# Attention and two expert layers in one kernel: rank products one slot later, scores in a tile of their own, tables inside the branch, half tiles with four score products

**Trace summary.** How to read it: one execution, slowest core, us unless ns; L and a number is a source line. 1 busy time by engine, 2 the same in 40 slices (tenths; PEclk the granted TensorE clock), 3 DMA queues, 4 the chain that set the end, 5 groups by cost and what they waited for, 6 DMA issues and landing times.

```text
span 1031.9 us, 25277 instructions
## 1 busy us (share of the span) xinstructions
PE 983.7 (95%) x6666; PEld 689.4 (67%) x6666; DVE 664.0 (64%) x2715; ACT 341.5 (33%) x1087; POOL 192.0 (19%) x406
## 2 busy tenths in 40 slices
PE   4999999998999999999999998999999999999993
PEld 3888888876656747674767675666757665676771
DVE  6788888855796877687767668545454445435332
ACT  4877777742232232222222222112221212112111
POOL 1122222422121211222121232201110101111011
PEclk9999999999999999999999999999999999999997
DMA  9975668664124515151515150366525245211100
GB/s 176 224 181 146 154 157 239 258 266 115 33 81 163 187 43 188 42 187 42 189 42 193 43 198 26 73 207 207 186 68 173 86 146 180 61 31 41 36 20 13
DMA packets 148576, 131.65 MB, mean 128 GB/s; under 512 B 96204, under 2 KB 121100, under 8 KB 146320
## 3 DMA queue, kind: packets, MB, share of 16 engines
q1 hardware_dynamic: 123136, 51.42, 21.8%
q10 hardware_dynamic: 17376, 57.75, 15.2%
q0 software_dynamic: 7984, 21.56, 6.0%
HBM read 102.52 MB, written 26.92 MB: 125 GB/s over the span
## 4 chain that ended last, share of the span: by engine, by line
PE 52%; issue 23%; DMA 12%; POOL 5%; DVE 4%; POOLq 1%; ACT 1%; SPq 1%; DVEq 0%; ACTq 0%
PE bank L1625 14%; PE bank L1635 13%; DMA bins<-q_in,sidx 10%; PE bank L1519 7%; PE bank L1571 5%; PE bank L1610 4%; PE bank L1747 4%; PE bank L1723 3%; POOL q_in L877 3%; POOL pad_p L820 2%; PE bank L1537 1%; DMA kv<-in_k_dram 1%; PE bank L1731 0%; POOL x_g L656 0%; ACT q_in L1055 0%
## 5 line engine op out<-in xcount | busy, mean ns | idle before, releaser
L1625 PEld LDWEIGHTS bank<-x_gt,w_sb 128*128 128x128 f32 x1856 | 211.9, 193 | 10.5 <-issue 8.1
L1625 PE MATMUL bank<-x_gt,w_sb 128*128 128x128 f32 x1856 | 215.9, 277 | 2.4 <-ACT x_gt L986 2.4
L1635 PE MATMUL bank<-w_sb,h_t 128*128 128x512 f32 x464 | 204.1, 593 | 1.5 <-ACT h_t L1048 1.5
L820 POOL TENSOR_TENSOR pad_p<-zeros 128x1 f32<-128x1 f32 x159 | 36.1, 227 | 763.8 <-DVE y_two L1422 229.3
L1635 PEld LDWEIGHTS bank<-w_sb,h_t 128*128 128x128 f32 x464 | 85.9, 190 | 98.7 <-issue 98.7
L1048 ACT ACTIVATE h_t<-bank 128x256 f32<-128x256 f32 x168 | 61.6, 383 | 248.1 <-PE bank L1625 240.3
L1286 DVE STREAM_TRANSPOSE x_st<-x_g 128x512 f32<-128x512 f32 x66 | 73.1, 1107 | 53.2 <-DMA pay<-bins 42.4
L1625 PEld LDWEIGHTS bank<-x_gt,kv 128*128 128x128 f32 x832 | 94.2, 192 | 5.0 <-issue 3.5
L1625 PE MATMUL bank<-x_gt,kv 128*128 128x128 f32 x832 | 95.8, 276 | 0.6 <-ACT x_gt L986 0.6
L1635 PE MATMUL bank<-kv,h_t 128*128 128x512 f32 x208 | 93.4, 602 | 0.0
L1085 ACT ACTIVATE y_two<-y_two 128x512 f32<-128x512 f32 x32 | 20.2, 630 | 192.1 <-DVE y_two L1422 152.4
(11 more groups left out here) (207 smaller groups left out, 1358.4 us busy)
## 6 DMA issues: line engine op xcount, KB each, us to landing
w_sb<-in_moe_w_dram ACTq DMA_DIRECT2D x18, 2048.0 KB, 11.2
kv<-in_moe_w_dram ACTq DMA_DIRECT2D x8, 2048.0 KB, 11.2
x_g<-bins SPq DMA_DIRECT2D x388, 32.0 KB
w_sb<-in_moe_w_dram SPq DMA_DIRECT2D x4, 2048.0 KB, 15.1
q_in<-in_q_dram SPq DMA_DIRECT2D x24, 256.0 KB, 3.7
kv<-in_k_dram SPq DMA_DIRECT2D x24, 256.0 KB, 4.4
kv<-in_v_dram SPq DMA_DIRECT2D x24, 256.0 KB, 3.5
kv<-in_moe_w_dram SPq DMA_DIRECT2D x2, 2048.0 KB, 16.5
```

What stands on the lines that cost most here:

```text
L820: return nc.gpsimd.tensor_tensor(pad_p[:, at:at + 1], zeros[:, 0:1], zeros[:, 0:1], ALU.add)
L1625: m_ = T.matmul(banks[k][:, f * P:(f + 1) * P], w1[:, c * FF + at:c * FF + at + P], x_gt[:, c, :], start=(c == 0), stop=(c == KC - 1))
L1635: m_ = T.matmul(banks[4][:, :], h_t[:, c, :], w2[:, c * DM:(c + 1) * DM], start=(c == 0), stop=(c == FC - 1))
```

**Starting point.**

| what | value |
|---|---|
| time, median of 3 runs | 1034.08 us (1033.91 to 1035.81) |
| the profiled execution, and its span | 1034.19 us, 1031.9 us |
| TensorE matmul, busy | 983.7 us, 95% of the span |
| VectorE, ScalarE, GpSimd, busy | 664.0 us (64%), 341.5 us (33%), 192.0 us (19%) |
| granted TensorE clock, mean | 0.992 |
| full slot in the first layer, TensorE | 14.5 us from start to start (541.78 to 556.26 us) |
| half slot in the first layer, TensorE | 8.8 us (532.95 to 541.78 us) |
| score product on VectorE, 128x512 with a sum | 0.69 us, eight to a slot |
| scaling of a full result tile | 0.75 us |
| scaling of a half tile, two instructions | 0.68 and 0.52 us |
| first and second expert layer | about 225 to 640 us, about 634 us to the end |

**Reference program.**

```python
def reference(**kwargs):
    x = attention(q, k, v)                    # (4, 8, 768, 64), 8 global columns, a window of 96, ALiBi bias
    x = x.transpose(0, 2, 1, 3).reshape(3072, 512)
    x = moe(x, w_gate, w_output_gate, w1, w2)
    return moe2(x, expert_emb, tau, w1, w2)

def moe(x):                                   # N, D, E, F = 3072, 512, 8, 1024
    logits = x @ w_gate
    e_idx = argmax(logits, axis=1)
    gate_w = softmax(logits)[arange(N), e_idx]
    eom = 1 / (1 + exp(-(x @ w_output_gate)))
    for e in range(8):
        mask = e_idx == e
        out[mask] = gate_w[mask] * eom[mask, e] * (relu(x[mask] @ w1[e]) @ w2[e])
    return out

def moe2(x):
    logits = cosine(x, expert_emb) / tau      # every row against the 8 embeddings
    e_idx = argmax(logits, axis=1)
    for e in range(8):
        mask = e_idx == e
        out[mask] = softmax(logits)[mask, e] * (relu(x[mask] @ w1[e]) @ w2[e])
    return out
```

**Change tried.** The rank products of slot i-1 are issued in slot i, between its two matrix products, and ask for a choice (`hot`) one slot older. `y_rows` moves from ahead of the scaling of a tile into `next_scores`, behind the score products. The scores, the squared norm and the row's number go to a tile `y_pay` of their own, which GpSimd copies into the row buffer. A half tile holds its 64 rows twice, on both halves of the partitions, so that four products of each half replace eight; the embeddings of partitions 64 to 127 are loaded in the other order, in three DMAs. Its scaling and its sum are one instruction. The table of the first layer is computed inside both branches of the `If` on `fast`, ahead of the jump to the common code. The bias tables are made in four parts: the first four heads ahead of the first scores, the rest in the first three steps.

```diff
@@ -875,7 +879,11 @@
                     pool.wait_ge(L.y, i + (1 + FIRST))
                     hold_pool()
                     nc.gpsimd.tensor_copy(y_row[:, 0:DM], y_sb).then_inc(L.yc, 1)
+                    pool.wait_ge(L.row, i + (1 + FIRST))
+                    hold_pool()
+                    nc.gpsimd.tensor_copy(y_row[:, DM:DM + E + 2], y_pay[:, :]).then_inc(L.yp, 1)
                     pool.wait_ge(L.yc, i + (1 + FIRST))
+                    pool.wait_ge(L.yp, i + (1 + FIRST))
                     pool.wait_ge(L.pos, i + (2 + FIRST))
                     hold_pool()
                     nc.gpsimd.indirect_dma_start(
...
@@ -988,7 +996,13 @@
 
             def load_emb():
 
-                act.dma_start(emb, expert_emb.rearrange("e d -> (e d)").partition_broadcast(P)).then_inc(s_emb_ld, 16)
+                half = E // 2
+                act.dma_start(emb[0:UNIT, :], expert_emb.rearrange("e d -> (e d)").partition_broadcast(UNIT))\
+                    .then_inc(s_emb_ld, 16)
+                for at, es in ((0, slice(half, E)), (half * DM, slice(0, half))):
+                    act.dma_start(emb[UNIT:P, at:at + half * DM],
+                                  expert_emb[es, :].rearrange("e d -> (e d)").partition_broadcast(UNIT))\
+                        .then_inc(s_emb_ld, 16)
 
             def first_copy():
 
...
@@ -1073,11 +1087,15 @@
                         act.wait_ge(L.d, i + (1 + FIRST))
                         nc.scalar.activation(d8_out[:, :], d8[:, :], ACT.Exp, accum_out=e_sum[:, :]).then_inc(L.ex, 1)
 
-                def high_sums(i):
-
+                def other_sums(i):
+
+                    act.wait_ge(L.sc, i + (1 + FIRST))
                     act.wait_ge(L.mm2, i + (1 + FIRST))
                     act.wait_ge(L.y, i + FIRST)
-                    nc.scalar.activation(tmp_b[0:UNIT, :], banks[4][UNIT:P, :], ACT.Copy).then_inc(L.yt, 1)
+                    if n == 0:
+                        nc.scalar.activation(tmp_b[UNIT:P, :], banks[4][0:UNIT, :], ACT.Copy, scale=scale[0:UNIT, :])
+                    nc.scalar.activation(tmp_b[0:UNIT, :], banks[4][UNIT:P, :], ACT.Copy,
+                                         scale=scale[UNIT:P, :]).then_inc(L.yt, 1)
 
                 def squares(i):
                     act.wait_ge(L.y, i + (1 + FIRST))
...
@@ -1154,8 +1172,6 @@
             link(V.scalar_tensor_tensor(out=n_f[:, 6:7], in0=ng, scalar=float(GLOBAL_COLS), in1=n_f[:, 6:7],
                                         op0=ALU.is_le, op1=ALU.mult))
             V.tensor_copy(fast_i[:, :], n_f[:, 6:7]).then_inc(s_flag, 1)
-            dve.wait_ge(s_flag, 1)
-            fast = dve.value_load(fast_i[0:1, 0:1], min_val=0, max_val=1)
 
             k0, k1, dist = keep[:, 0, :], keep[:, 1, :], keep[:, 2, :]
             link(V.tensor_scalar(k1, rel_win, 0.0, None, ALU.is_ge))
...
@@ -1182,17 +1198,16 @@
 
 
             scratch = x_t[:, :, :].rearrange("p c t -> p (c t)")
-            bias_table(link, 0, k0, scratch[:, 0:WIN], scratch[:, WIN:], range(H), True)
-
-            for h in range(H):
-                last = V.memset(slope_c[:, h:h + 1], -slopes[h])
-            link(last)
-
-            link(V.tensor_scalar(t_const[:, 0, :], first_row, 1.0 / P, None, ALU.mult))
-            link(V.tensor_copy(g_pre[:, GROUP, :], t_const[:, 0, :]))
-            link(V.tensor_copy(pre1[:, :], t_const[:, 0, :]))
-
-            link(V.memset(taken[:, :], 0.0))
+            few = range(0, H // 2)
+            rest = range(H // 2, H)
+            bias_table(link, 0, k0, scratch[:, 0:WIN], scratch[:, WIN:], few, True)
+
+            def first_counts(link):
+                link(V.tensor_scalar(t_const[:, 0, :], first_row, 1.0 / P, None, ALU.mult))
+                link(V.tensor_copy(g_pre[:, GROUP, :], t_const[:, 0, :]))
+                link(V.tensor_copy(pre1[:, :], t_const[:, 0, :]))
+                link(V.memset(taken[:, :], 0.0))
+
             link_table = Chain(dve, s_table)
 
             def invert_sums(b, j):
...
@@ -1248,10 +1263,14 @@
                             V.tensor_tensor_reduce(neg_s[:, k, i, :], score_banks[i][:, k * WIN:(k + 1) * WIN],
                                                    nbias[:, c, 2 * (2 * half + k) + i, :], 1.0, 3e38, ALU.add, ALU.min,
                                                    neg_m[:, i, at:at + 1]).then_inc(scored, 1)
-                if isinstance(b, int) and b == 0 and u < 2:
-
-                    bias_table(link_table, 1, k1, scratch[:, 0:WIN], scratch[:, WIN:],
-                               (range(0, 4), range(4, H))[u], u == 0)
+                if isinstance(b, int) and b == 0 and u < 3:
+
+                    if u == 0:
+                        bias_table(link_table, 0, k0, scratch[:, 0:WIN], scratch[:, WIN:], rest, False)
+                    else:
+                        bias_table(link_table, 1, k1, scratch[:, 0:WIN], scratch[:, WIN:], (few, rest)[u - 1], u == 1)
+                    if u == 2:
+                        first_counts(link_table)
                 t = u - 1
                 if exists(b, t, SUPER):
 
...
@@ -1400,7 +1419,11 @@
                         chain(V.tensor_scalar(g_tmp4[:, 1:2], e_sum[:, :], 1e-9, None, ALU.add))
                         chain(V.scalar_tensor_tensor(out=g_tmp4[:, 2:3], in0=e_sig[:, :], scalar=1.0,
                                                      in1=g_tmp4[:, 1:2], op0=ALU.add, op1=ALU.mult))
-                    V.reciprocal(scale[:, :], g_tmp4[:, 2:3]).then_inc(L.sc, 1)
+                    if half:
+                        issue(V.reciprocal(scale[UNIT:P, :], g_tmp4[0:UNIT, 2:3]))
+                        V.reciprocal(scale[0:UNIT, :], g_tmp4[0:UNIT, 2:3]).then_inc(L.sc, 1)
+                    else:
+                        V.reciprocal(scale[:, :], g_tmp4[:, 2:3]).then_inc(L.sc, 1)
                     dve.wait_ge(L.sc, i + (1 + FIRST))
                     if n == 1:
                         ids = mine[:, E + 1:E + 2]
...
@@ -1425,8 +1448,9 @@
                     dve.wait_ge(L.mm2, i + (1 + FIRST))
                     dve.wait_ge(L.yt, i + 1)
                     y_free(i)
-                    chain(V.tensor_tensor(y_sb[0:UNIT, :], banks[4][0:UNIT, :], tmp_b[0:UNIT, :], ALU.add))
-                    V.tensor_scalar(y_sb[0:UNIT, :], y_sb[0:UNIT, :], scale[0:UNIT, :], None, ALU.mult).then_inc(L.y, 1)
+                    rows = P if n == 0 else UNIT
+                    V.scalar_tensor_tensor(out=y_sb[0:rows, :], in0=banks[4][0:rows, :], scalar=scale[0:rows, :],
+                                           in1=tmp_b[0:rows, :], op0=ALU.mult, op1=ALU.add).then_inc(L.y, 1)
 
                 def y_rows(i):
 
...
@@ -1437,20 +1461,28 @@
                     chain(V.tensor_reduce(r1[:, 0:1], cmp1[:, :], AX.X, ALU.add))
                     V.tensor_tensor(sidx[:, :], r1[:, 0:1], r1[:, 1:2], ALU.add).then_inc(L.pos, 1)
 
-                def next_scores(i):
+                def next_scores(i, half):
 
                     dve.wait_ge(L.y, i + (1 + FIRST))
                     V.memset(pad_v[:, 0:1], 0.0)
                     ids = pay[:, bass.ds(i + 1, 1), 2 * E:2 * E + 1].rearrange("p o c -> p (o c)")
                     issue(V.tensor_scalar(r1[:, 4:5], ids, 0.0, None, ALU.is_gt))
-                    issue(V.tensor_tensor(pre1[:, :], pre1[:, :], hot1[:, :], ALU.add))
-                    for e in range(E):
+                    for e in range(E // 2 if half else E):
                         t_ = V.tensor_tensor_reduce(dot_out[e], y_sb, emb[:, e * DM:(e + 1) * DM], 1.0, 0.0,
                                                     ALU.mult, ALU.add, dot[:, e:e + 1])
                     chain(t_)
-                    dve.wait_ge(L.yc, i + (1 + FIRST))
-                    neg = y_row[:, DM:DM + E]
-                    chain(V.tensor_tensor(neg, dot[:, :], emb_inv, ALU.mult))
+                    y_rows(i)
+                    issue(V.tensor_tensor(pre1[:, :], pre1[:, :], hot1[:, :], ALU.add))
+                    dve.wait_ge(L.yp, i + FIRST)
+                    neg = y_pay[:, 0:E]
+                    few = E // 2
+                    if half:
+                        issue(V.tensor_tensor(neg[0:UNIT, 0:few], dot[0:UNIT, 0:few], emb_inv[0:UNIT, 0:few], ALU.mult))
+                        chain(V.tensor_tensor(neg[0:UNIT, few:E], dot[UNIT:P, 0:few], emb_inv[UNIT:P, 0:few], ALU.mult))
+                    else:
+                        issue(V.tensor_tensor(neg[0:UNIT, :], dot[0:UNIT, :], emb_inv[0:UNIT, :], ALU.mult))
+                        issue(V.tensor_tensor(neg[UNIT:P, 0:few], dot[UNIT:P, few:E], emb_inv[UNIT:P, few:E], ALU.mult))
+                        chain(V.tensor_tensor(neg[UNIT:P, few:E], dot[UNIT:P, 0:few], emb_inv[UNIT:P, 0:few], ALU.mult))
                     chain(V.tensor_reduce(r1[:, 2:3], neg, AX.X, ALU.min))
                     chain(V.scalar_tensor_tensor(out=cmp1[:, :], in0=neg, scalar=r1[:, 2:3], in1=desc,
```

(64 more changed lines are left out.)

**Effect.** The edit cost 1.4% of the run time.

| kernel | median | against before, 95% interval |
|---|---|---|
| before | 1034.66 us | |
| after | 1048.59 us (1047.64 to 1054.82) | 1.0143 (1.0119 to 1.0167) |

The account below looks back on a forecast made before the run. TensorE, busy 95% of the span, was taken as the bound, only its waits winnable: -5.9 - 3 - 1 - 0.5 + 5, with about 1.5 us of small waits, is -4 us: 1030.2 us, between 1024.5 and 1036.

Parts of the forecast that it names:

- new small waits: Allowance in the sum for small waits that the change newly brings, no place named: about 1.5 us lost.
- The 5 us for the layer's end: End of the first layer: last positions, the second layer's tables and its slot 2 come about 5 us later: plus 5 us.
- The wait for the choice goes away (5.9 us): Rank products: TensorE waits 5.9 us for the choice of the slot before; asking one slot older removes it.
- Between full tiles this is hidden (about 12.3 us against 14.5): Between full tiles the scatter starting about 6 us later is hidden, about 12.3 us against TensorE's 14.5.
- its way to the slow side: Eight expert ends: late results hold ScalarE's squares and the next ReLU, 1.2 us each, ending at 1040 us; slower 0.15.
- 3 us at the entry of the first layer: First expert layer's entry: tables ahead of the jump start later loads 5 to 8 us earlier; 3 us of TensorE's waits won.
- The bias tables in parts give 1 us: First scores: they follow TensorE's own first products, so bias tables in parts give only about 1 us.
- The short half tiles: Half tiles: four score products of 0.69 us instead of eight keep VectorE in step; no gain of their own in the sum.
- 0.5 us from the last half tile: Last half tile: being shorter, it gives 0.5 us.

**Why the prediction was wrong.**

I forecast 1030.2 us, within 1024.5 to 1036; 1048.6 us was measured, 13.9 us over the kernel before (1034.7). The main cause is the late order: rank products a slot later and the place of a tile behind its score products. Putting that alone back gave 1032.3 us, so it costs 16.3 us. Most of it is ScalarE: with the late order kept, and only the squares of a tile moved behind the next tile's ReLU, the kernel took 1035.1 us, so 13.5 us came back. What is left of the late order, 2.8 us, is some 7 us won inside the first layer and 8.9 us lost at its end. Around it stand two smaller losses, the embeddings in three loads instead of one (4.6 us) and the bias tables in parts (3.3 us by the medians, visible only once the loads were moved), and gains of 10.0 us that were left when all three were undone (1025.3 us; it is called the repaired version from here on).

The step that failed is the term of 1.5 us for "new small waits": the waits that the late result brings through ScalarE's order cost 13.5 us. The 5 us for the layer's end was too small besides, and the loads had no term.

- **The wait for the choice goes away (5.9 us).** Right: no such wait is left after. But it was bought with a later scatter.
- **"Between full tiles this is hidden (about 12.3 us against 14.5)".** Right for full tiles: a full slot of TensorE takes 14.6 us after, without a wait. In half tiles it failed, and with it the 1.5 us. I followed the late result to TensorE's second product, which has 7.4 us of slack, and not through ScalarE, which works in order: it does the squares of a tile, which wait for its result, ahead of the ReLU of the next one. In a half tile TensorE needs that ReLU after 3.7 us, and where a half tile follows another the late result misses it. After, TensorE waited 14.4 us in four places for this ReLU; with the squares moved behind it the kernel took 1035.1 us instead of 1048.6. The forecast had this mechanism as its way to the slow side, at 1.2 us for each of eight experts and with too small a chance. It acts at four places, not eight, and costs far more at each.
- **What a wait costs.** I priced waits by their length alone. After an idle stretch of 3.5 us TensorE ran with a granted clock of 0.50, and 16 products took 5.65 us instead of 3.65. In three of the four places this came on top; in the fourth, 2.98 us idle, the granted clock stayed at 1.00. The Trainium skill ("TensorE: Matmul & The Clock Gate", section "HAM oscillation — how this bites in real kernels") describes a wait for data that puts the clock down, so that the next tile starts cold. The trace agrees in those three places: 0.50 is 1.2 GHz.
- **The end of the layer costs 5 us.** The place was right, the size too small. From the start of the last full tile to slot 2 of the second layer it took 58.2 us before and 66.6 us after, and slot 2's first product another 1.6 us for its low clock. With the order back it took 55.1 us, so the late order costs 11.5 us there, and still 8.9 us with the squares moved. I took the scatter to start 6 us later; against the start of the last full tile the scatter issued in it starts 8.7 us later (624.97 after 614.30 us, before 610.50 after 608.56 us). One term was missing: the last tiles follow one another through score products, place, scatter, copy and result, so that each passes its delay on; the scatter ahead, beside a load of weights, took 7.7 us to land. The early loads of GpSimd are not what can be mended in it: a slot earlier they held a full tile instead of the half one, and the time stayed within the spread (1047.9 us; 1046.7 us by three of four executions). Which share of the 11.5 us is theirs and which the last place's stays open.
- **3 us at the entry of the first layer.** Right in itself: with the tables behind the jump again the repaired version lost 3.2 us. After, it couldn't be seen, since the counts came 6.5 us later, with the embeddings' loads issued ahead of them on ScalarE.
- **The loads had no term at all.** Cut in three, they held ScalarE 3.0 us ahead of the copy of the turned tile, and the last piece landed at about 235.8 us instead of 225.4, beside 4 MB of weights. With SyncE issuing them 5 us earlier, ahead of the weights, 4.6 us came back; the issuing engine and the earlier time were not tried apart. The Trainium skill ("DMA: Bandwidth & Descriptors", section "Rules for kernel authors") advises against two transfers to disjoint halves of the partitions and for one over all 128. Beside the weights the traces agree: on the kernel before the single load took 11.8 us from issue to landing, and cut in three, with the weights asked for at the same time (216.3 us), the last piece landed 20 us after the first issue. Ahead of the weights they don't show a cost: there the three pieces were in after some 12 us.
- **The bias tables in parts give 1 us.** Wrong in sign: the score products near 42 us come 1.9 us later than before, and with the loads repaired whole tables gave 3.3 us by the medians (1044.0 to 1040.8 us), in executions that overlap. Ahead of the first scores VectorE had 3.8 us to spare, since TensorE's first scores end between 16.4 and 16.5 us in both kernels; in the first three steps the parts put more work on VectorE, and the time shows up there. VectorE's timeline at its first scores, first before and then after:

```profile
16.51 0.42 DVE L1248 CUSTOM_DVE_ANT_0 neg_s<-bank,nbias 128x256 f32<-128x256 f32 x1 [0.68 <-DVE taken L1195]
```
```profile
16.48 0.42 DVE L1263 CUSTOM_DVE_ANT_0 neg_s<-bank,nbias 128x256 f32<-128x256 f32 x1 [3.83 <-issue]
```

- **The short half tiles had no term of their own.** They are worth 8.7 us with the early order, the largest single gain that was measured: with eight products again the repaired version went from 1025.3 to 1033.9 us.
- **0.5 us from the last half tile.** From its start to the end of the span it was 24.1 us before and 23.9 us after: 0.2 us, in one trace of each.

**What to carry to other kernels.**

Follow a late result through every engine that works in order, not only to the one that needs it: what stands behind the waiting instruction is late as well, and moving that instruction (here the squares, behind the next ReLU) gave back 13.5 us of 16.3. Price a wait of TensorE of 2 to 5 us above its length: with the clock that fell after it, it cost some 2 us more in three places of four here. Work taken from ahead of a wait that stays, and put where its engine is the bound, is a loss; and a gain ahead of a transfer that lands no earlier for it shows only when the transfer is moved too.

**What the runs showed of the hardware.**

- Issuing a DMA is work of the engine that issues it: on ScalarE 0.35 us for the one load, and 0.55, then 2.59 us for two more (2.3 to 2.4 us in two other versions, 1.25 us in three); no run shows what made them long.
- After the jump from attention to the layers VectorE stood 5.25 to 5.6 us with nothing to wait for in 14 of the 17 traces (7.3 us in one, hidden behind a wait in two), whatever came next, tables or scales; with the tables there, a second gap of 4.1 to 4.6 us followed a few instructions on. The Trainium skill ("Advanced Engine Details and Errata", section "ISA Cache") gives the engines a cache of few lines for their code; no run here shows what was loaded in these gaps.
- A scatter of a tile was seen as landed 2.4 to 4.8 us after its issue began in quiet, mostly 3.3 us, and 6.6 to 10.2 us after it beside a load of weights in nearly all cases (7.7 us for the one at the end of the first layer after).
- TensorE came back at the low clock, 1.2 GHz, after idle stretches of 2.1 us and more (with the order put back, slot 2 took 8.84 us for a first product of 7.4 after 2.18 us idle), but not in each case: 2.25 and 2.98 us in the kernel after and 3.10 us in the version with the loads moved and the bias tables whole were followed by a granted clock of 1.00.
